# Values for all four partition groups in one transfer, and finished rows stored for two heads at once

## The chip, the cores and the metric

The kernel runs on one core of one Trainium2 chip. The metric is the device time of one execution in microseconds. One core has five engines with queues of their own: TensorE (PE; PEld is its weight load), VectorE (DVE), ScalarE (ACT), GpSimd (POOL) and SyncE (SP). SyncE computes nothing here; it waits on semaphores and issues transfers. 16 DMA engines carry all transfers, whichever engine issued them.

## The reference

Three steps stand one behind the other. The change lies in the first.

```python
def _attn_ref(q, k, v, w1, b1, w2):              # q, k, v: 4 batches, 8 heads, 576 positions, 64 wide
    scores = scale * np.matmul(q, k.transpose(0, 1, 3, 2))
    ...
    bias = np.maximum(x @ w1 + b1, 0.0) @ w2     # x from the distance of two positions
    scores = scores + bias.transpose(2, 0, 1)[None, :, :, :]
    attn = np.exp(scores - np.max(scores, axis=-1, keepdims=True))
    attn = attn / (np.sum(attn, axis=-1, keepdims=True) + 1e-09)
    return np.matmul(attn, v)

x = attn_out.transpose(0, 2, 1, 3).reshape(B * S, H * D)   # 2304 tokens of 512
x = _moe_ref(x=x, ...)     # every token through one of 8 experts: relu(x @ w1[e]) @ w2[e], times its gate
return _moe2_ref(x=x, ...) # max of three products and relu, then one last product
```

## The kernel before

**Units.** The four batches are two pairs. A unit is one head of one pair: `unit(it, u)` is head `it`, pair `u`, 16 units in all. In a unit, steps `s` = 0 to 4 go over the query tiles. TensorE makes scores in PSUM (`s_ps`, L635 and L643), VectorE adds the bias tile and takes the maximum (L779) and turns the exponentials (L791) that ScalarE makes (L833). TensorE multiplies the turned probabilities by the values (`values`, L679) into `o_ps`, turns the result (L695), ScalarE copies it to `x_tok`, and GpSimd scales it there by the sums (L564). The engines run the middle heads in a loop; VectorE and ScalarE have head 0 and head 7 written out, TensorE head 0.

**The values.** The value matmuls work in four groups of 32 partitions (`QUADRANTS`), and each group needs the same 32 rows of values in its own partitions. `v_raw[u]` has 128 partitions of 9216 bytes. `load_values` (L396 to L399) fills it with four transfers from the same 32 rows of the input, one for each group. There is one buffer for each pair, so `values_rows(it, u)` first waits until the value matmuls of `unit(it - 1, u)` are done (`o_filled`), and `values` on TensorE waits for `v_in[u]`.

**The rows.** `store_rows` (L372 to L375) writes the 64 columns of one head of one pair from `x_tok` to `x_dram` in HBM. That is 128 partitions x 9 tiles, each a run of 256 bytes. It waits for GpSimd's scaling (`x_scaled`). The rows are read by the experts' gathers (L1316), which wait until all stores are counted in `x_stored[u]`. `x_tok` keeps all heads beside each other, so a store frees nothing during the attention; behind it the area becomes the ring of expert weights.

**SyncE's order.** One queue, written out by hand. For each head `it`: five bias tiles for head `it` (each waits until VectorE has read the old tile), keys and queries of head `it + 1` for pair 0, a piece of expert weights (heads 1 to 4), values for pair 0, keys and queries for pair 1, a piece of weights, the store of head `it - 2` for pair 1, values for pair 1, the store of head `it - 1` for pair 0. Heads 5 and 6 are a loop on SyncE.

**What follows.** When the last units are done, the first weights, the tables of the routing and the expert weights are loaded, GpSimd gathers token rows, and 25 tiles of tokens go through the experts. The attention ends near 290 us.

Of the kernel before, what the change touches and what calls it, by code (L numbers as in the profile page):

```python
# [24 lines left out]
P = 128  # L25
BANK = 512
BATCH, HEADS, SEQ, DH = 4, 8, 576, 64
HIDDEN = 32
# [3 lines left out]
PAIRS = BATCH // 2  # L32
TILES = 2 * FULL + 1
# [5 lines left out]
EXPERTS = 8  # L39

GATE = 2 * EXPERTS
TURNED = GATE + P


# [186 lines left out]
KEY_BLOCKS = SEQ // HIDDEN  # L231
QUADRANTS = P // HIDDEN


def lay_out(inputs):

    arrays = {name: np.ascontiguousarray(inputs[name]) for name in _INS}

    def by_dimension(a):
        return a.reshape(PAIRS, 2, HEADS, SEQ, DH).transpose(0, 2, 1, 4, 3)

    turned = by_dimension(arrays["q"])
    queries = np.zeros((PAIRS, HEADS, 2, DH, FULL * P + 2 * REM), np.float32)
    queries[..., :FULL * P] = turned[..., :FULL * P]
    for b in range(2):  # L250
        queries[:, :, b, :, FULL * P + b * REM:FULL * P + (b + 1) * REM] = turned[:, :, b, :, FULL * P:]
    arrays["q"] = queries.reshape(PAIRS, HEADS, P, FULL * P + 2 * REM)
    arrays["k"] = np.ascontiguousarray(by_dimension(arrays["k"])).reshape(PAIRS, HEADS, P, SEQ)
    gate = np.zeros((2, DH, HEADS, 3, EXPERTS), np.float32)
    for b in range(2):
        gate[b, :, :, b, :] = gate[b, :, :, 2, :] = arrays["moe_w_gate"].reshape(HEADS, DH, EXPERTS).transpose(1, 0, 2)
    arrays["moe_w_gate"] = gate.reshape(P, HEADS, 3 * EXPERTS)
    values = arrays["v"].reshape(PAIRS, 2, HEADS, KEY_BLOCKS, HIDDEN, DH).transpose(0, 2, 4, 1, 3, 5)
    arrays["v"] = np.ascontiguousarray(values).reshape(PAIRS, HEADS, HIDDEN, 2 * KEY_BLOCKS * DH)
    return arrays  # L260


def build_attention(nc, sem, q, k, v, w1, b1, w2, bias_flat, identity_dram, routing, x_dram, x_stored, x_tok, x_tok_at, stage, early_weights, near_done, w2_done, first_weights, w1_done, stage_in, w_gate):
# [4 lines left out]
    with ExitStack() as ctx:  # L268
# [10 lines left out]

        turn_gate = sb("turn_gate", [P, HEADS, TURNED + EXPERTS])  # L280
        gate_w = sb("gate_w", [P, HEADS, GATE + EXPERTS])
        gate_raw = sb("gate_raw", [P, FULL, 2 * EXPERTS])
# [4 lines left out]
        v_raw = [sb(f"v_raw{u}", [P, 2, KEY_BLOCKS, DH]) for u in range(2)]  # L287
# [26 lines left out]
        q_in, k_in, v_in = sems("q_in", 2), sems("k_in", 2), sems("v_in", 2)  # L314
# [9 lines left out]
        EARLY_HEADS = len(early_weights) // 2  # L324
# [44 lines left out]

            return n + 2  # L370

        def store_rows(eng, it, u):  # L372
            eng.wait_ge(x_scaled, scaled(unit(it, u)))
            eng.dma_start(x_dram.rearrange("(t p) d -> p t d", p=P)[:, u * TILES:(u + 1) * TILES, bass.ds(it * DH, DH)],
                          x_tok[:, u * TILES:(u + 1) * TILES, bass.ds(it * DH, DH)]).then_inc(x_stored[u], 16)  # L375

        def token_bias(pool):

# [12 lines left out]
            pool.wait_ge(tok_bias_made, 4)  # L391
            nc.gpsimd.tensor_tensor(routing["logits"][:], bias_of[:, 0], bias_of[:, 1], ALU.add).then_inc(gate_added, 1)

        VALUE_LOADS = 16 * QUADRANTS

        def load_values(eng, it, u):  # L396
            rows = v[u, bass.ds(it, 1)].rearrange("a j x -> (a j) x")
            for a in range(QUADRANTS):
                eng.dma_start(v_raw[u][a * HIDDEN:(a + 1) * HIDDEN].rearrange("p b c d -> p (b c d)"), rows).then_inc(v_in[u], 16)  # L399

        def keys_queries(sp, it, u):
            if not (isinstance(it, int) and it == 0):
# [21 lines left out]

        x_ps, x_ps_shared = o_ps[:, :, 0:TURNED], o_ps[:, 0, TURNED:TURNED + P + EXPERTS]

# [23 lines left out]
        def sync_part(sp, later_loads):  # L450
            def bias_tile(it, t):
                rows = bias_flat[BIAS_ROWS:BIAS_ROWS + SEQ * BIAS_PITCH].rearrange("(i x) -> i x", x=BIAS_PITCH)
                if t < FULL:
                    sp.dma_start(bias[:, t, :], rows[t * P:(t + 1) * P, bass.ds(it * WIDE, SEQ)]).then_inc(bias_in[t], 16)
                else:
                    for half in range(2):
                        sp.dma_start(bias[half * REM:(half + 1) * REM, t, :],
                                     rows[t * P:SEQ, bass.ds(it * WIDE, SEQ)]).then_inc(bias_in[t], 16)

            def bias_rows(it):  # L460
                for t in range(JB):
                    if t < FULL:
                        sp.wait_ge(biased[1], FULL * unit(it - 1, 1) + (t + 1))
                    else:
                        sp.wait_ge(biased[0], STEPS * unit(it - 1, 1) + STEPS)
                    bias_tile(it, t)

            def after_step(sp, s):
                if s == -1:
                    keys_queries(sp, 0, 0)  # L470
                if s == 8:
                    sp.dma_start(gate_w[:], w_gate).then_inc(gate_w_in, 16)
                if s == 30:
                    keys_queries(sp, 0, 1)
                if s in BIAS_TILE_AT:
                    t = BIAS_TILE_AT[s]
                    steps = min((t + 1) * P, SEQ) // BIAS_ROWS
                    for r in range(BIAS_STAGES):
                        sp.wait_ge(bias_stored[r], 16 * stored_by(r, steps))
                    bias_tile(0, t)  # L480

            bias_sync(sp, after_step)

            def early_load(n):
                if n >= SHORT_RING:
                    sp.wait_ge(w2_done, n - SHORT_RING + 1)
                sp.dma_start(stage[:, n % SHORT_RING, :], early_weights[n][0]).then_inc(stage_in[n % SHORT_RING], 16)

            def values_rows(it, u):
                sp.wait_ge(o_filled, unit(it - 1, u) + 1)  # L490
                load_values(sp, it, u)

            for u in range(2):
                load_values(sp, 0, u)
                keys_queries(sp, 1, u)
                if u == 0:
                    sp.dma_start(turn_gate[:, 0, GATE:TURNED], identity_dram).then_inc(turn_gate_in, 16)
            for it in range(1, EARLY_HEADS + 1):
                bias_rows(it)
                keys_queries(sp, it + 1, 0)  # L500
                early_load(2 * it - 2)
                values_rows(it, 0)
                keys_queries(sp, it + 1, 1)
                early_load(2 * it - 1)
                if it > 1:
                    store_rows(sp, it - 2, 1)
                values_rows(it, 1)
                store_rows(sp, it - 1, 0)
            with sp.Fori(EARLY_HEADS + 1, HEADS - 1) as it:
                bias_rows(it)  # L510
                keys_queries(sp, it + 1, 0)
                values_rows(it, 0)
                keys_queries(sp, it + 1, 1)
                store_rows(sp, it - 2, 1)
                values_rows(it, 1)
                store_rows(sp, it - 1, 0)
            bias_rows(HEADS - 1)
            values_rows(HEADS - 1, 0)
            store_rows(sp, HEADS - 3, 1)
            values_rows(HEADS - 1, 1)  # L520
            store_rows(sp, HEADS - 2, 0)

            for n in range(SHORT_RING):
                sp.wait_ge(w2_done, SHORT_RING + n + 1)
                sp.dma_start(stage[:, n, :], first_weights[n][0]).then_inc(stage_in[n], 16)
            store_rows(sp, HEADS - 2, 1)
            store_rows(sp, HEADS - 1, 0)
            for n in range(SHORT_RING, HALF_LOADS):
                sp.wait_ge(w1_done, n - SHORT_RING + 1)
                sp.dma_start(stage[:, n % SHORT_RING, :], first_weights[n][0]).then_inc(stage_in[n % SHORT_RING], 16)  # L530
            later_loads(sp, o_filled)

        def gpsimd_part(pool):
# [57 lines left out]
            pool.wait_ge(gate_w_in, 16)  # L591
            nc.gpsimd.tensor_copy(turn_gate[:, :, 0:GATE], gate_w[:, :, 0:GATE])
            nc.gpsimd.tensor_copy(turn_gate[:, :, TURNED:], gate_w[:, :, GATE:])
            key_rests(1, 0)
# [518 lines left out]
def build_moe(nc, sem, w, inputs, x_tok, x_tok_at, stage, stage_in, x_dram, x_stored, x_rows, slots, slots_at, near_done, w1_done, w2_done, far,  # L1113
# [10 lines left out]
    with ExitStack() as ctx:  # L1124
# [54 lines left out]
        u = last("u", [P, 2, KF2, N_LAST], F32R)  # L1179
# [88 lines left out]
        def early_loads(sp, o_filled):  # L1268

            sp.wait_ge(o_filled, PAIRS * HEADS)  # L1270
            sp.dma_start(numbers[:], numbers_dram).then_inc(numbers_in, 16)
            sp.wait_ge(x_stored[0], 16 * HEADS)
            for n, (rows, _, _) in enumerate(half_group(1, 0)):
                sp.dma_start(raw(n, rows), rows).then_inc(chunk_in[n], 16)

        def sync_part(sp):
            sp.wait_ge(x_stored[1], 16 * HEADS)
            for n, (rows, _, _) in enumerate(half_group(1, 1)):
                sp.dma_start(raw(HALF_LOADS + n, rows), rows).then_inc(second_in[n], 16)

# [21 lines left out]
        def gpsimd_part(pool):  # L1302
# [15 lines left out]
                    .then_inc(x_in[r], 16)  # L1318

            for u in range(PAIRS):  # L1320
                pool.wait_ge(x_stored[u], 16 * HEADS)
            pool.wait_ge(source_done, 1)
            for t in range(UP_FRONT):
                if t == FREE_ROWS:
# [675 lines left out]
```

## Time and profile before

| | |
|---|---|
| median of 3 runs | 942.52 us (940.28 to 944.61) |
| the profiled execution | 940.05 us, its span 938.3 us |
| TensorE busy | 883.4 us, 94% of the span |
| VectorE, ScalarE, GpSimd busy | 535.4, 341.8 and 329.4 us |
| moved by SyncE's and ScalarE's queues | 74.04 MB and 30.56 MB |
| issues of values | 64 of 288 KB |
| stores of rows | 16 of 288 KB, one of them on ScalarE's queue |

Times of the profile count from the start of the span. L12 is line 12 of the kernel. Busy time of an engine leaves out its waits and its issuing of transfers. "Idle before" is the time that an engine stood still ahead of an instruction, with what released it; "issue" there means that the profile shows nothing it waited for. The DMA share is the mean busy share of the 16 DMA engines; it can come out slightly above 1 in a short stretch, since a packet is counted where it begins.

### The profile page before, as it was taken

To read this page: it belongs to the slowest core of one execution; us is meant where nothing else is said; L and a number is where in the kernel's file an instruction comes from. 1 tells how busy PE (TensorE), PEld (TensorE's weight loads), DVE (VectorE), ACT (ScalarE), POOL (GpSimd) and SP (SyncE) were. 2 spreads that over 40 slices of the span, in tenths; PEclk is the share of its full clock that TensorE was granted. 3 is DMA by queue.
4 is the path that set the end of the run, shared out by engine and by line. 5 is a ranking of instruction groups with operands and counts; after the bars stand their busy time and mean duration, and the time that the engine had idled before them with its cause. 6 is when DMAs were issued, how large, how long until landed. Compare 5 with 4: busy or idle time off the path is not lost.

```text
span 938.3 us, 24929 instructions
## 1 busy us (share of the span) xinstructions
PE 883.4 (94%) x9803; PEld 759.1 (81%) x9803; DVE 535.4 (57%) x1008; ACT 341.8 (36%) x750; POOL 329.4 (35%) x347
## 2 busy tenths in 40 slices
PE   6877899998998799999999999999999999999998
PEld 3456677777776588888888888889999999999997
DVE  7987889999995754444444764454424242323231
ACT  6975677787775233220002321242010101111000
POOL 0235545543431698540004662676210202010100
PEclk9978999999999899999999999999999999999999
DMA  4789688888775886530003551562110102000001
GB/s 156 268 237 250 182 202 228 219 228 227 183 179 188 286 270 208 168 112 24 23 23 101 160 189 48 161 194 104 57 45 12 57 1 68 1 34 1 34 1 34
DMA packets 70715, 121.13 MB, mean 129 GB/s; under 512 B 26648, under 2 KB 29992, under 8 KB 68600
## 3 DMA queue, kind: packets, MB, share of 16 engines
q1 hardware_dynamic: 46440, 74.04, 27.2%
q10 hardware_dynamic: 18784, 30.56, 10.9%
q0 software_dynamic: 5424, 15.58, 5.1%
q8 instruction: 49, 0.80, 0.4%
q14 instruction: 18, 0.15, 0.0%
HBM read 93.25 MB, written 26.90 MB: 128 GB/s over the span
## 4 chain that ended last, share of the span: by engine, by line
PE 73%; DVE 11%; issue 7%; POOL 3%; ACT 2%; DMA 1%; DVEq 1%; ACTq 0%; POOLq 0%
PE moe_banks L1577 24%; PE moe_banks L1498 14%; PE moe_banks L1532 13%; PE moe_banks L1594 8%; PE o_ps L679 5%; DVE hid L153 4%; DVE pT L791 3%; PE s_ps L643 3%; DVE probs L779 2%; PE moe_banks L1516 2%; POOL slots L1306 2%; PE moe_banks L1480 1%; DMA x_behind<-x_rows_by_tile,source 1%; ACT x_tok L874 1%; PE s_ps L635 1%
## 5 line engine op out<-in xcount | busy, mean ns | idle before, releaser
L1306 POOL TENSOR_TENSOR slots<-x_tok,slots 128x512 fp32r<-128x512 f32 (+1 forms) x116 | 140.8, 1253 | 152.7 <-ACT slots L1397 152.5
L1577 PE MATMUL moe_banks<-yT,slots 128*128 128x384 f32 x1080 | 193.1, 334 | 0.0
L1577 PEld LDWEIGHTS moe_banks<-yT,slots 128*128 128x128 f32 x1080 | 187.9, 188 | 0.5
L1397 ACT CAST slots<-x_tok 128x512 fp32r<-128x512 f32 (+1 forms) x116 | 67.7, 602 | 239.6 <-PE moe_banks L1498 124.2
L1498 PE MATMUL moe_banks<-slots,xT 128*128 x600 | 145.6, 399 | 0.6 <-issue 0.6
L1532 PE MATMUL moe_banks<-slots,hT 128*128 x600 | 140.4, 390 | 1.1 <-POOL slots L1306 0.6
L1532 PEld LDWEIGHTS moe_banks<-slots,hT 128*128 128x128 f32 x600 | 112.5, 188 | 25.0 <-issue 1.7
L1498 PEld LDWEIGHTS moe_banks<-slots,xT 128*128 128x128 f32 x600 | 112.4, 191 | 24.1 <-issue 1.0
L833 ACT ACTIVATE probs<-probs,negmax 128x576 f32<-128x576 f32 x144 | 111.1, 772 | 57.1 <-DVE negmax L779 55.9
L779 DVE CUSTOM_DVE_ANT_0 probs<-s_ps,bias 128x576 f32<-128x576 f32 x144 | 103.5, 752 | 23.0 <-PE s_ps L643 15.6
L679 PE MATMUL o_ps<-pT,v_raw 32*64 32x160 f32 (+1 forms) x4608 | 98.0, 295 | 13.2 <-issue 6.2
L791 DVE STREAM_TRANSPOSE pT<-probs 128x576 f32<-128x576 f32 x144 | 104.0, 757 | 0.0
L679 PEld LDWEIGHTS o_ps<-pT,v_raw 32*64 32x64 f32 x4608 | 79.1, 131 | 25.3 <-issue 23.7
L1830 DVE TENSOR_TENSOR best<-best,moe_banks 128x384 f32<-128x384 f32 x36 | 19.9, 554 | 132.0 <-PE moe_banks L1577 128.0
L1350 POOL DMA_INDIRECT out<-o,out_row_of x15 | 14.7, 982 | 198.7 <-ACT o L1435 198.7
L643 PE MATMUL s_ps<-kT,qT 64*128 64x288 f32 x720 | 65.8, 316 | 13.7 <-DVE negmax L779 12.1
L536 POOL TENSOR_TENSOR kT<-k_raw,kT 128x576 fp32r<-128x576 f32 x16 | 28.1, 1757 | 139.1 <-ACT kT L839 139.1
L1594 PE MATMUL moe_banks<-wo,u 128*128 128x512 f32 x324 | 76.5, 393 | 0.0
L643 PEld LDWEIGHTS s_ps<-kT,qT 64*128 64x128 f32 x720 | 51.5, 191 | 28.9 <-issue 14.6
L1428 ACT COPY best<-moe_banks 128x384 f32<-128x384 f32 x33 | 15.8, 479 | 152.8 <-PE moe_banks L1577 152.7
L1733 DVE COPY y<-moe_banks 128x512 f32<-128x512 f32 x25 | 17.3, 691 | 92.9 <-PE moe_banks L1532 92.9
L1594 PEld LDWEIGHTS moe_banks<-wo,u 128*128 128x128 f32 x324 | 60.1, 188 | 12.2
(186 smaller groups left out, 1015.6 us busy)
## 6 DMA issues: line engine op xcount, KB each, us to landing
x_tok<-in_moe_w ACTq DMA_DIRECT2D x96, 256.0 KB, 3.1
v_raw<-in_v SPq DMA_DIRECT2D x64, 288.0 KB, 5.5
bias_table<-staged SPq DMA_DIRECT2D x36, 296.0 KB, 3.1
bias<-bias_table SPq DMA_DIRECT2D x32, 288.0 KB, 5.5
result_rows<-y SPq DMA_DIRECT2D x25, 256.0 KB, 2.2
q_raw<-in_q SPq DMA_DIRECT2D x16, 320.0 KB, 3.8
k_raw<-in_k SPq DMA_DIRECT2D x16, 288.0 KB, 3.0
x_tok<-in_moe_w ACTq DMA_DIRECT2D x24, 192.0 KB, 2.5
```

The costliest lines, as they stand in the source:

```text
L153: last = nc.vector.tensor_scalar(hid[:, s % RING, q, 0:n], both[:, 0:n], scale[:, u:u + 1], nb1[:], ALU.mult, ALU.max)
L643: last = nc.tensor.matmul(s_ps[:, slot, half, 0:HALF], qT[u][a][lanes, s * P:(s + 1) * P], kT[u][c][lanes, keys], start=(n == 0), stop=ends)
L679: last = nc.tensor.matmul(o_ps[b * DH:(b + 1) * DH, a, columns], v_raw[u][lanes, b, c, :], pT[u][lanes, tiles, c * HIDDEN:(c + 1) * HIDDEN ...
L779: nc.vector.tensor_tensor_reduce(probs[:, step, b * SEQ:(b + 1) * SEQ].rearrange("p (a j) -> p a j", a=2), s_ps[:, slot, :, 0:HALF], bias[ ...
L791: nc.vector.transpose(pT[u][:, turned_tile(s, b), :], probs[:, step, b * SEQ:(b + 1) * SEQ]).then_inc(turned, 1)
L833: nc.scalar.activation(row, row, ACT.Exp, bias=negmax[:, 2 * step + b:2 * step + b + 1], scale=-1.0, accum_out=sums[:, u, tile:tile + 1]). ...
L1306: nc.gpsimd.tensor_tensor(rest, raw(n, rows), near.bitcast(F32), ALU.subtract).then_inc(part_done(e, part)[0], 1)
L1397: nc.scalar.copy(near, raw(n, rows)).then_inc(near_done, 1)
L1498: return nc.tensor.matmul(h_ps[:, side, :], xT[t % 2][:, a, d * P:(d + 1) * P], weights(parity, b, d * FF + side * BANK), start=first, sto ...
L1532: last = nc.tensor.matmul(y_ps, hT[:, a, f * P:(f + 1) * P], weights(parity, b, 2 * PER_W + f * MODEL), start=(f == 0 and n == 0), stop=(f ...
L1577: last = nc.tensor.matmul(u_ps[m], final_weight(far, slots, m, d, a, f), yT[:, c, d, :], start=(d == 0 and k == 0), stop=(d == KD - 1 and ...
L1594: last = nc.tensor.matmul(o_ps[j], u[:, c, f, j * P:(j + 1) * P], wo[:, a, f, :], start=(f == 0 and k == 0), stop=(f == KF2 - 1 and k == 2))
```

## The change

The input of values is laid out on the host with its 32 rows repeated four times, so that it has 128 rows for each pair and head. `load_values` then issues one transfer of 1152 KB over 128 partitions in place of four of 288 KB. The bytes moved into the core stay the same. `store_rows` can take two heads: for heads 0 to 5 it stores heads 0 and 1, 2 and 3, 4 and 5 together, in runs of 512 bytes; for pair 1 ahead of the values at odd `it`, for pair 0 behind them at even `it`. Heads 6 and 7 keep single stores. A pair's stores are five (`ROW_STORES`) in place of eight, and the waits count so. SyncE's loop over heads 5 and 6 is written out.

```diff
--- before.py
+++ after.py
@@ -39,6 +39,7 @@
 EXPERTS = 8
 
 GATE = 2 * EXPERTS
+ROW_STORES = HEADS // 2 + 1
 TURNED = GATE + P
 
 
@@ -256,7 +257,8 @@
         gate[b, :, :, b, :] = gate[b, :, :, 2, :] = arrays["moe_w_gate"].reshape(HEADS, DH, EXPERTS).transpose(1, 0, 2)
     arrays["moe_w_gate"] = gate.reshape(P, HEADS, 3 * EXPERTS)
     values = arrays["v"].reshape(PAIRS, 2, HEADS, KEY_BLOCKS, HIDDEN, DH).transpose(0, 2, 4, 1, 3, 5)
-    arrays["v"] = np.ascontiguousarray(values).reshape(PAIRS, HEADS, HIDDEN, 2 * KEY_BLOCKS * DH)
+    values = np.ascontiguousarray(values).reshape(PAIRS, HEADS, HIDDEN, 2 * KEY_BLOCKS * DH)
+    arrays["v"] = np.tile(values, (1, 1, QUADRANTS, 1))
     return arrays
 
 
@@ -369,10 +371,12 @@
 
             return n + 2
 
-        def store_rows(eng, it, u):
+        def store_rows(eng, it, u, heads=1):
+
             eng.wait_ge(x_scaled, scaled(unit(it, u)))
-            eng.dma_start(x_dram.rearrange("(t p) d -> p t d", p=P)[:, u * TILES:(u + 1) * TILES, bass.ds(it * DH, DH)],
-                          x_tok[:, u * TILES:(u + 1) * TILES, bass.ds(it * DH, DH)]).then_inc(x_stored[u], 16)
+            columns = slice((it + 1 - heads) * DH, (it + 1) * DH)
+            eng.dma_start(x_dram.rearrange("(t p) d -> p t d", p=P)[:, u * TILES:(u + 1) * TILES, columns],
+                          x_tok[:, u * TILES:(u + 1) * TILES, columns]).then_inc(x_stored[u], 16)
 
         def token_bias(pool):
 
@@ -391,12 +395,11 @@
             pool.wait_ge(tok_bias_made, 4)
             nc.gpsimd.tensor_tensor(routing["logits"][:], bias_of[:, 0], bias_of[:, 1], ALU.add).then_inc(gate_added, 1)
 
-        VALUE_LOADS = 16 * QUADRANTS
+        VALUE_LOADS = 16
 
         def load_values(eng, it, u):
-            rows = v[u, bass.ds(it, 1)].rearrange("a j x -> (a j) x")
-            for a in range(QUADRANTS):
-                eng.dma_start(v_raw[u][a * HIDDEN:(a + 1) * HIDDEN].rearrange("p b c d -> p (b c d)"), rows).then_inc(v_in[u], 16)
+            rows = v[u, bass.ds(it, 1)].rearrange("a p x -> (a p) x")
+            eng.dma_start(v_raw[u][:].rearrange("p b c d -> p (b c d)"), rows).then_inc(v_in[u], 16)
 
         def keys_queries(sp, it, u):
             if not (isinstance(it, int) and it == 0):
@@ -502,21 +505,24 @@
                 values_rows(it, 0)
                 keys_queries(sp, it + 1, 1)
                 early_load(2 * it - 1)
-                if it > 1:
-                    store_rows(sp, it - 2, 1)
+                if it % 2 and it > 1:
+                    store_rows(sp, it - 2, 1, 2)
                 values_rows(it, 1)
-                store_rows(sp, it - 1, 0)
-            with sp.Fori(EARLY_HEADS + 1, HEADS - 1) as it:
+                if it % 2 == 0:
+                    store_rows(sp, it - 1, 0, 2)
+            for it in range(EARLY_HEADS + 1, HEADS - 1):
                 bias_rows(it)
                 keys_queries(sp, it + 1, 0)
                 values_rows(it, 0)
                 keys_queries(sp, it + 1, 1)
-                store_rows(sp, it - 2, 1)
+                if it % 2:
+                    store_rows(sp, it - 2, 1, 2)
                 values_rows(it, 1)
-                store_rows(sp, it - 1, 0)
+                if it % 2 == 0:
+                    store_rows(sp, it - 1, 0, 2)
             bias_rows(HEADS - 1)
             values_rows(HEADS - 1, 0)
-            store_rows(sp, HEADS - 3, 1)
+            store_rows(sp, HEADS - 3, 1, 2)
             values_rows(HEADS - 1, 1)
             store_rows(sp, HEADS - 2, 0)
 
@@ -1269,12 +1275,12 @@
 
             sp.wait_ge(o_filled, PAIRS * HEADS)
             sp.dma_start(numbers[:], numbers_dram).then_inc(numbers_in, 16)
-            sp.wait_ge(x_stored[0], 16 * HEADS)
+            sp.wait_ge(x_stored[0], 16 * ROW_STORES)
             for n, (rows, _, _) in enumerate(half_group(1, 0)):
                 sp.dma_start(raw(n, rows), rows).then_inc(chunk_in[n], 16)
 
         def sync_part(sp):
-            sp.wait_ge(x_stored[1], 16 * HEADS)
+            sp.wait_ge(x_stored[1], 16 * ROW_STORES)
             for n, (rows, _, _) in enumerate(half_group(1, 1)):
                 sp.dma_start(raw(HALF_LOADS + n, rows), rows).then_inc(second_in[n], 16)
 
@@ -1318,7 +1324,7 @@
                     .then_inc(x_in[r], 16)
 
             for u in range(PAIRS):
-                pool.wait_ge(x_stored[u], 16 * HEADS)
+                pool.wait_ge(x_stored[u], 16 * ROW_STORES)
             pool.wait_ge(source_done, 1)
             for t in range(UP_FRONT):
                 if t == FREE_ROWS:
```

## Rows read from the trace of the kernel before

**Rows 1.** The page's part 2, 40 equal slices, busy tenths: TensorE and DMA engines.

```profile
PE   6877899998998799999999999999999999999998
...
DMA  4789688888775886530003551562110102000001
```

**Rows 2.** Chain of waits over 0 to 450 us: shares by line, then start, length, what.

```profile
by line: issue 14.3%; PE moe_banks L1498 14.1%; PE moe_banks L1532 12.2%; PE o_ps L679 10.3%; DVE hid L153 8.8%; DVE pT L791 7.2%; PE s_ps L643 6.9%; DVE probs L779 4.4%; PE moe_banks L1516 2.2%; DMA x_behind<-x_rows_by_tile,source 1.7%; AC
...
179.37 1.62 PE o_ps L679 x58
```

**Rows 3.** Table by stretch, one attention unit each; last columns: TensorE clock, DMA share, GB/s.

```profile
138.11:152.01 13.90, 12.41 (x352) 10.23 (x353) 12.76 (x30) 10.69 (x30) 7.53 (x9) 1.00 0.91 252
...
152.01:165.49 13.48, 12.40 (x353) 10.24 (x353) 12.78 (x30) 10.70 (x30) 7.53 (x9) 1.00 0.79 196
...
165.49:179.37 13.88, 12.41 (x352) 10.23 (x353) 12.76 (x30) 10.69 (x30) 7.51 (x9) 1.00 0.95 264
...
206.73:220.23 13.50, 12.42 (x353) 10.26 (x353) 12.78 (x30) 10.71 (x30) 5.01 (x7) 1.00 0.66 162
...
247.60:261.11 13.51, 12.41 (x353) 10.24 (x353) 12.78 (x30) 10.70 (x30) 5.02 (x7) 1.00 0.83 220
```

**Rows 4.** SyncE's own waits, 100 to 320 us: total, times, longest.

```profile
SPq L404 <- POOL qT L540: 39.4, 5, 8.1
SPq L399 <- PE o_ps L679: 30.7, 13, 11.2
```

**Rows 5.** Timeline of SyncE's queue, steady attention: start, length, issue.

```profile
161.13 1.72 SPq L399 DMA_DIRECT2D v_raw<-in_v  x4
162.89 0.42 SPq L374 DMA_DIRECT2D x_rows_by_tile<-x_tok  x1
163.36 6.75 SPq L454 DMA_DIRECT2D bias<-bias_table  x4
```

**Rows 6.** DMA issues, whole span: size of each, median us from issue to landing.

```profile
v_raw<-in_v SPq DMA_DIRECT2D x64, 288.0 KB, 5.5
...
k_raw<-in_k SPq DMA_DIRECT2D x16, 288.0 KB, 3.0
...
x_rows_by_tile<-x_tok SPq DMA_DIRECT2D x15, 288.0 KB, 6.1
```

**Rows 7.** Timeline of TensorE, before the steady units: matmuls behind a stall, [idle before].

```profile
82.68 1.04 PE L679 MATMUL o_ps<-pT,v_raw 32*64 32x160 f32 x38 [2.17 <-issue]
...
98.88 0.53 PE L679 MATMUL o_ps<-pT,v_raw 32*64 32x160 f32 x15 [1.95 <-issue]
...
115.70 1.06 PE L679 MATMUL o_ps<-pT,v_raw 32*64 32x128 f32 x45 [1.16 <-issue]
```

**Rows 8.** Table by stretch, those three stalls; last columns as in rows 3.

```profile
80.52:82.68 2.16, 0.00 (x0) 0.00 (x0) 2.16 (x6) 1.62 (x4) 1.39 (x2) 1.00 1.08 313
96.93:98.88 1.95, 0.00 (x1) 0.00 (x1) 1.65 (x4) 1.28 (x4) 1.87 (x5) 1.00 0.03 14
114.55:115.70 1.15, 0.00 (x0) 0.00 (x0) 1.15 (x4) 0.42 (x1) 1.07 (x3) 1.00 0.78 261
```

**Rows 9.** Chain of waits behind the attention: start, length, what.

```profile
306.81 7.82 DMA x_behind<-x_rows_by_tile,source
...
315.79 7.66 PE moe_banks L1498 x24
...
338.50 5.50 PE moe_banks L1498 x24
```

**Rows 10.** Table by stretch, those slow matmuls; last columns as in rows 3.

```profile
316.00:318.00 2.00, 2.00 (x6) 1.59 (x5) 1.97 (x4) 0.71 (x2) 0.00 (x1) 0.50 1.04 415
```

**Rows 11.** DMA issues of the stretch 163.3 to 163.9 us, to landing.

```profile
bias<-bias_table SPq DMA_DIRECT2D x1, 288.0 KB, 7.2
```

**Rows 12.** Timeline of VectorE at a step to the next head.

```profile
173.31 0.76 DVE L779 CUSTOM_DVE_ANT_0 probs<-s_ps,bias 128x576 f32<-128x576 f32 x1 [0.20 <-DVE pT L791]
```

**Rows 13.** The page's part 2, count of DMA packets by size.

```profile
DMA packets 70715, 121.13 MB, mean 129 GB/s; under 512 B 26648, under 2 KB 29992, under 8 KB 68600
```

## The prediction

> **What bounds the kernel now.** I read the slices of the page first [rows 1]. For the first third of the span, where the attention runs, the DMA engines are busy seven to nine tenths of the time; after that they are mostly idle. So if transfers limit anything, they do so in the attention, and all that the change touches is there. A high share alone does not tell whether anyone waits, so the chain of waits over the first 450 us comes next [rows 2]. In its list by line stand TensorE, VectorE and "issue"; the only transfer in it is the gather of token rows behind the attention. No load of values, keys, queries or bias tiles and no store is on it.
>
> Then one period of the steady attention, cut into single units (a unit is one head of one pair of batches) [rows 3]. TensorE is busy 12.4 us of each, VectorE 12.8. The units of one kind last 13.48 and 13.50 us, at a DMA share of 0.79 and of 0.66. Those of the other kind last 13.90 and 13.88 us at 0.91 and 0.95, and one such unit at 0.83, the last, only 13.51. A unit therefore does not get longer when the queue has a fifth more to do. It is a ring of score matmul, bias and maximum on VectorE, exponential, transposition and value matmul, and its length is theirs. The 0.4 us between the kinds goes with the place: the long kind holds the step from one head to the next, where the engines close a loop, and the last of the row, which is short, is the step into the head that VectorE and ScalarE run behind their loop. I take it as the loop's, and keep the other reading as a bound.
>
> SyncE, whose instructions the change shortens, stands waiting itself: for GpSimd's query rests before it loads new keys, 39.4 us, and for the value matmuls before it loads new values, 30.7 us [rows 4].
>
> **Fewer issues on SyncE.** Four issues of values take 1.72 us, 0.43 each [rows 5]. One in their place saves 1.29 us for each of 16 units, 20.6 us of SyncE in all. Behind them in the same queue come a store and the five bias tiles of the next head; they go out up to 1.3 us sooner. SyncE's time is covered by its own waits of [rows 4]; were they gone, those 20 us would count only for what waits for its loads. Writing its last two loop rounds out adds no DMA and leaves every wait where it was. The code becomes longer by two heads' worth of issues, read while SyncE waits. I put both at 0.
>
> **One transfer of values in place of four.** A quarter of 288 KB over 32 partitions lands, in the median, 5.5 us after its issue, keys of the same size over 128 partitions 3.0 us [rows 6]. The four of a unit end about 1.72 + 5.5 = 7.2 us after the first issue. The one transfer of 1152 KB should lie between 3.0 us (all four at the price of one keys load) and 7.2 us (nothing gained but the issues); I take 5, as both sides' rows are of the same memory and the bytes do not shrink. Who waits? The values issued at 161.13 us feed the value matmuls of the unit that begins at 179.37 us [rows 2, 5]: 18.2 us, of which 7.2 are used. Shorter by 2 us, the transfer is 2 us more idle: 0 at either end of the range.
>
> **Stores of two heads at once.** The 12 single stores of heads 0 to 5 become six, of 576 KB in 512-byte runs, and four single ones stay. A store of 288 KB lands after 6.1 us [rows 6], most of it spent behind the values issued just before it. The double one has as many runs, so it can cost as little as one store or as much as two; between the ends I take nearer to one, as the run count stays. Nobody reads these rows before the last head's own stores have landed, and those stay as they are. Direct price 0. What it can do is stand in the way: at the even heads it is queued ahead of the next head's bias tiles (the slower rival).
>
> **Relief for others on the same DMA engines.** This is the only term that could reach the path. In steady units it is 0 by [rows 3]; if instead the 0.4 us between the kinds were the queue's, at most five long units would give back 5 x 0.38 = 1.9 us, which I keep as a bound. Before the steady state, TensorE stands still three times in the middle of value matmuls, for 2.17, 1.95 and 1.16 us, and waits for nothing that the profile shows [rows 7]. One explanation would be its own program being loaded past a full queue. But the table of exactly those stretches [rows 8] shows a share of 1.08 in the first and of 0.03 in the second: with idle DMA engines the stall is 1.95 us, with full ones 2.16. Relief is worth the difference, 0.2 us, once; the third, at 0.78, is already shorter. Bound on the other side: both stalls that stand at a busy queue vanish, 2.16 + 1.15 = 3.3 us.
>
> **Behind the attention.** The first gathers land after 7.82 us in the chain, and right behind them 24 matmuls take 7.66 us where 24 of a later tile take 5.50 [rows 9]: the granted clock is 0.50 there, the lower level of 1.2 GHz [rows 10], after TensorE had waited for the gathers. The change moves nothing there: the loads and the stores of head 7 ahead of the gathers keep their order, sizes and waits. If the gather came at another moment the lower clock might be missed, or come twice: 7.66 - 5.50 = 2.2 us to either side. Central value 0.
>
> **Sum.** 0 + 0 + 0 - 0.2 + 0: the profiled execution of 940.05 us becomes about 939.8. It stands 2.5 us under the median of the runs shown, 942.52, which itself spans 940.28 to 944.61; so the median becomes 942.3 us. About 0.5%, or 4.7 us, is what a measurement of this kernel can tell from no change, and the sum is far inside it.
>
> **Rivals.** *Faster: the queue sets the pace after all.* The share of 0.8 to 0.95 in the attention speaks for it, and the bounds give its price: 1.9 + 3.3 = 5.2 us, 937.3 us. Against it: units of equal length at different shares, and a stall as long without traffic as with it. The Trainium skill, "SBUF — State Buffer", section "Summary: rules for kernel authors", advises exactly this for a DMA-bound transfer: 128 partitions, one DMA and not several; read that way, the kernel ought to get faster. The rows do not bear out its condition here, since no engine waits for the transfers. Chance 0.15.
>
> *Slower: the double store makes a bias tile late.* The first bias tile of a head has the thinnest margin of all loads: issued at 163.36 us, landed 7.2 us later at 170.6, and read by VectorE at 173.31 [rows 5, 11, 12]; 2.7 us are left. At the even heads 576 KB instead of 288 KB now stand before it. VectorE would wait in front of its maximum, and TensorE's next scores, ScalarE's exponential and the whole ring behind it. It decides when the tile is later by more than 2.7 us; three heads are concerned, so to lose 4.8 us each must overrun its margin by 1.6 us, a tile 4.3 us later than now. That gives 947.3 us. Against it: a whole store costs 6.1 us with all its queueing, its second half thus hardly 4, and the values ahead of it give back 1.3 us of issue and some of the transfer. Chance 0.09.
>
> *The change does not do what it says.* Four quarters may already keep all DMA engines busy, so that one transfer takes as long as the four together; the share in the units then stays, and the time is that of before, 942.5 us. For it: bytes and rows read are the same. Against it: 5.5 against 3.0 us for equal bytes. On this point the Trainium skill, "SBUF — State Buffer", section "Door 1: The DMA port swizzle", says that 32 partitions reach only eight of the sixteen ports and gives 189 GB/s against 328 GB/s over 128 partitions at 1 MiB; by that the 1.18 MB of a unit would go from 6.2 to 3.6 us, an estimate from the page. The two landings point the same way. Chance 0.14.
>
> **How the numbers follow.** Forecast (real relief of the queue, hidden) 0.62, the faster case 0.15, the slower one 0.09, no effect on the transfers 0.14. Within 0.5%: 0.62 + 0.14 = 0.76; faster by more 0.15; slower by more 0.09. The range reaches down to the faster case, 942.5 - 5.2 = 937.3, and up by the one clock period that could be added, 942.5 + 2.2 = 944.7; the slower case stays outside with less than 1 in 10.
>
> **What the profile after should show.** 16 issues of values of 1152 KB and 9 stores on SyncE's queue, six of them of 576 KB. Packets under 512 B, 26648 now [rows 13], should fall by the 12 stores' 12 x 128 x 9 = 13824 runs and by the end packets of the issues that are gone. The DMA share of the units of [rows 3] falls, while their lengths stay at 13.5 and 13.9 us: that is the test of the main step. If the long units shrink toward 13.5, the 0.4 us were the queue's. The stalls of [rows 7] should stay near 2 us; if they are gone, the relief term was mis-sized. A VectorE wait for a bias tile at the head steps would prove the slower rival. The prediction is wrong if a unit's length moves at all with the share.

## The result: 936.72 us against 942.34 us

The changed kernel takes 936.72 us in the median of 6 runs (934.92 to 938.74), the kernel before 942.34 us (940.28 to 944.61, 6 runs). The ratio is 0.9932 with a 95% interval of 0.9912 to 0.9951: 5.6 us or 0.7% faster. That lies 0.6 us below the range of the prediction.

The page of the changed kernel first, its DMA engines in 40 slices, the packets and SyncE's queue:

```profile
DMA  4777577567656887430004562562110102000001
...
DMA packets 62939, 121.13 MB, mean 130 GB/s; under 512 B 11960, under 2 KB 22216, under 8 KB 60824
...
q1 hardware_dynamic: 38664, 74.04, 23.8%
```

Beside [rows 1] the slices of the attention, the third to the twelfth, fall from 6 to 9 tenths to 5 to 7 with the same bytes moved. Packets under 512 B fall from 26648 to 11960 [rows 13]. The difference is 14688: the 13824 runs of the twelve single stores and 864 more, which is 16 for each of the 54 issues that are gone.

The issues of the changed kernel, with the size of one and the median time to landing:

```profile
v_raw<-in_v SPq DMA_DIRECT2D x16, 1152.0 KB, 6.6
...
bias<-bias_table SPq DMA_DIRECT2D x32, 288.0 KB, 4.5
...
x_rows_by_tile<-x_tok SPq DMA_DIRECT2D x6, 576.0 KB, 7.4
```

1152 KB of values land after 6.6 us, where the four quarters needed about 7.2; the 3.6 us of the prediction's estimate were not reached. The steady units, by the same table as [rows 3]:

```profile
134.95:148.85 13.90, 12.40 (x352) 10.23 (x353) 12.76 (x30) 10.70 (x30) 7.53 (x9) 1.00 0.84 274
148.85:162.34 13.49, 12.42 (x352) 10.26 (x353) 12.77 (x30) 10.70 (x30) 7.55 (x9) 1.00 0.64 218
162.34:176.22 13.88, 12.41 (x353) 10.24 (x353) 12.77 (x30) 10.71 (x30) 7.52 (x9) 1.00 0.73 245
203.58:217.07 13.49, 12.41 (x353) 10.24 (x353) 12.78 (x30) 10.70 (x30) 5.01 (x7) 1.00 0.58 177
```

The DMA shares are 0.84, 0.64, 0.73 and 0.58 where they were 0.91, 0.79, 0.95 and 0.66, and the lengths are 13.90, 13.49, 13.88 and 13.49 us, as they were to 0.02 us. Nothing was gained here. The gain stands ahead of these units. In TensorE's timeline of the changed kernel, 75 to 126 us, one group of value matmuls alone stands behind a stall for which the profile shows no cause ("issue"):

```profile
97.71 0.53 PE L685 MATMUL o_ps<-pT,v_raw 32*64 32x160 f32 x15 [0.95 <-issue]
```

One such stall is left, of 0.95 us; the kernel before has 2.17, 1.95 and 1.16 us [rows 7] and one of 0.20 us. The steady units therefore begin earlier: a unit's first value matmuls start at 121.46 us in place of 124.61. That is less than the 4.5 us that these stalls lost: in this execution the attention's first value matmul came 0.84 us later than in the one before (76.92 against 76.08 us), and the rest is not divided. At the first expert matmuls behind the gathers the lead is 315.79 - 312.47 = 3.32 us:

```profile
303.68 7.63 DMA x_behind<-x_rows_by_tile,source
...
312.47 7.61 PE moe_banks L1504 x24
```

The gather of 7.63 us and the slow matmuls of 7.61 us are those of [rows 9]. From there to the end the lead stays; the spans are 938.3 and 934.8 us. This one pair of profiles shows 3.5 us of the 5.6, since the profiled execution of before, 940.05 us, was faster than all six of its timed runs. Its mean granted clock of TensorE was 0.987, as in the changed kernel; over 24 more runs of the kernel before the middle value is 0.985. The 0.002 are 1.9 us in 940, an estimate, and would cover most of what is missing.

### The profile page after: what moved, and what is told of

It reads as the page before. It is cut to its first block, busy times and chain, and to the rows that moved or that the text cites. A ratio compares the mean times of both kernels' runs of the same rounds, so it can differ in the third digit from the quotient of the medians.

```text
span 934.8 us, 24784 instructions
## 1 busy us (share of the span) xinstructions
PE 883.0 (94%) x9803; PEld 760.0 (81%) x9803; DVE 536.1 (57%) x1008; ACT 341.7 (37%) x750; POOL 329.7 (35%) x347
## 2 busy tenths in 40 slices
DMA packets 62939, 121.13 MB, mean 130 GB/s; under 512 B 11960, under 2 KB 22216, under 8 KB 60824
## 4 chain that ended last, share of the span: by engine, by line
PE 73%; issue 7%; DVE 7%; ACT 5%; DMA 3%; POOL 3%; DVEq 1%; ACTq 0%; SPq 0%; POOLq 0%
PE moe_banks L1583 24%; PE moe_banks L1504 14%; PE moe_banks L1538 13%; PE moe_banks L1600 8%; PE o_ps L685 4%; DVE pT L797 4%; PE s_ps L649 3%; PE moe_banks L1522 2%; POOL slots L1312 2%; DVE probs L785 2%; DMA bias_table<-staged 2%; ACT staged L185 2%; PE moe_banks L1486 1%; ACT hid L177 1%; DMA x_behind<-x_rows_by_tile,source 1%
## 5 line engine op out<-in xcount | busy, mean ns | idle before, releaser
L649 PE MATMUL s_ps<-kT,qT 64*128 64x288 f32 x720 | 66.5, 319 | 14.3 <-DVE negmax L785 13.3
```

Source lines behind the costliest of these rows:

```text
L649: last = nc.tensor.matmul(s_ps[:, slot, half, 0:HALF], qT[u][a][lanes, s * P:(s + 1) * P], kT[u][c][lanes, keys], start=(n == 0), stop=ends)
```

## The experiments

**Three theories of the place.** Theory 1: TensorE passes through its code for the first time in heads 0 and 1; the code is loaded by the same 16 DMA engines, comes late behind the values, and the one transfer clears the way. Theory 2: the stores, or SyncE's written-out loop, bring the gain. Theory 3: the relief counts a little at every head.

All ratios are to the kernel before, measured beside each run. Values alone, with the input laid out as in the change, single stores and SyncE's loop as before:

```diff
-            for a in range(QUADRANTS):
-                eng.dma_start(v_raw[u][a * HIDDEN:(a + 1) * HIDDEN]..., rows).then_inc(v_in[u], 16)
+            eng.dma_start(v_raw[u][:].rearrange("p b c d -> p (b c d)"), rows).then_inc(v_in[u], 16)
```

> Only the values in one transfer; single stores and SyncE's loop as before. Theory 1 (TensorE's first pass through its code stands still because its code comes late behind the values' transfers): nearly the whole gain, ratio 0.992 to 0.996, and the stalls in the middle of value matmuls before 125 us shrink from about 5.9 us in sum to under 2.5. Theory 2 (the stores or SyncE's written-out loop bring the gain): ratio 0.998 to 1.002.

Measured: 938.1 us, ratio 0.9937 (0.9915 to 0.996). TensorE's waits, 75 to 126 us (in total, times, longest), hold a single one without a cause, in front of a score matmul:

```profile
PE s_ps L643 <- issue: 0.4, 1, 0.4
```

Stores alone, with the written-out loop:

```diff
-            with sp.Fori(EARLY_HEADS + 1, HEADS - 1) as it:
+            for it in range(EARLY_HEADS + 1, HEADS - 1):
...
-                store_rows(sp, it - 1, 0)
+                if it % 2 == 0:
+                    store_rows(sp, it - 1, 0, 2)
```

> Only the stores of two heads and SyncE's written-out loop; four transfers of values as before. Theory 1: ratio 0.998 to 1.002, stalls as before, above 4 us in sum. Theory 2: ratio 0.992 to 0.996.

Measured: 944.21 us, ratio 1.0006 (0.999 to 1.0022). The stalls are back, 6.7 us in sum, in TensorE's timeline:

```profile
84.24 1.04 PE L685 MATMUL o_ps<-pT,v_raw 32*64 32x160 f32 x38 [1.94 <-issue]
...
101.86 0.53 PE L685 MATMUL o_ps<-pT,v_raw 32*64 32x160 f32 x15 [3.37 <-issue]
...
119.75 1.07 PE L685 MATMUL o_ps<-pT,v_raw 32*64 32x128 f32 x45 [1.43 <-issue]
```

They stand where [rows 7] has them: in front of groups of 38, 15 and 45 matmuls. The same instructions are late each time, whatever the moment. Theory 2 falls.

One transfer for three heads only, and the complement. SyncE's loop is written out in both, since the head must be known there; the run before shows that this alone gains nothing:

```diff
+        ONE_TRANSFER = (0, 1, 2)          # the complement: (3, 4, 5, 6, 7)
...
+            if isinstance(it, int) and it in ONE_TRANSFER:
+                eng.dma_start(v_raw[u][:]..., rows).then_inc(v_in[u], 16 * QUADRANTS)
+                return
```

> One transfer of values for heads 0, 1 and 2 alone, four for heads 3 to 7; single stores. Theory 1: the same gain as with all heads, ratio 0.992 to 0.996, since TensorE passes through new code in heads 0 and 1 only. Theory 3 (the queue's relief counts a little at every head): three eighths of the gain, ratio about 0.9975.

> The complement: four transfers of values for heads 0 to 2, one for heads 3 to 7. Theory 1: no gain, ratio 0.998 to 1.002, and stalls above 4 us in sum. Theory 3: five eighths of the gain, ratio about 0.996.

Measured: heads 0 to 2 alone 937.12 us, ratio 0.9931 (0.9908 to 0.9954), the whole gain. Heads 3 to 7 alone 943.64 us, ratio 0.9999 (0.9985 to 1.0013), none. Theory 3 falls too. The stalls go with the time: 0.4 us in front of value matmuls in the first and 3.9 us in the second, just under the 4 that were expected. TensorE's waits of the first kernel, then the timeline of the second:

```profile
PE o_ps L684 <- issue: 0.4, 1, 0.4
PE s_ps L648 <- issue: 0.4, 1, 0.4
```

```profile
84.18 1.04 PE L684 MATMUL o_ps<-pT,v_raw 32*64 32x160 f32 x38 [1.26 <-issue]
...
100.36 0.53 PE L684 MATMUL o_ps<-pT,v_raw 32*64 32x160 f32 x15 [1.78 <-issue]
...
117.87 1.06 PE L684 MATMUL o_ps<-pT,v_raw 32*64 32x128 f32 x45 [0.87 <-issue]
```

**Is it the code?** The kernel before and the changed one, both with TensorE's loop over the heads written out, so that no head finds its code there already:

```diff
-            with pe.Fori(1, HEADS) as it:
+            for it in range(1, HEADS):
                 head(it, False)
```

> The kernel before with TensorE's loop over heads 1 to 7 written out, so that TensorE runs through new code in every head; nothing else changed. Theory 1 (its code comes late behind the values' transfers): stalls in the middle of value matmuls in every head, 2 to 4 us in each of heads 2 to 7, the kernel 10 to 25 us slower, ratio 1.010 to 1.027, and code packets on the instruction queue between 125 and 260 us. Theory 4 (the stalls belong to the start of the attention, whatever the code): no stalls behind 125 us, ratio 0.996 to 1.002.

> The changed kernel with TensorE's loop written out in the same way. Theory 1: few or no stalls in the middle of value matmuls, 0 to 1 us a head, so the distance to the other written-out kernel is three times that of the change or more, 12 to 25 us; against the kernel before a ratio of 0.990 to 1.000. Theory 4: the same distance as the change has, 5 to 6 us.

Measured: 969.18 us, ratio 1.0256 (1.0235 to 1.0278), and 952.56 us, 1.0099 (1.0081 to 1.0117). The distance is 16.6 us, three times that of the change: theory 1 had said 12 to 25, theory 4 (the start of the attention as the cause, whatever the code) 5 to 6. The first of the two has 23 packets on the instruction queue q8 between 125 and 260 us, where the looped kernels have none on that queue, and stalls of the same kind:

```profile
q8 instruction: 23, 0.38, 1.2%
```

```profile
146.41 2.39 PE L679 MATMUL o_ps<-pT,v_raw 32*64 32x160 f32 x50 [3.19 <-issue]
...
165.03 1.16 PE L679 MATMUL o_ps<-pT,v_raw 32*64 32x160 f32 x21 [1.77 <-issue]
...
243.53 0.62 PE L679 MATMUL o_ps<-pT,v_raw 32*64 32x128 f32 x4 [2.54 <-issue]
```

The second has 26 such packets and, in TensorE's waits of the same stretch, 1.7 us of such stalls in place of 11.3:

```profile
PE o_ps L685 <- issue: 1.7, 3, 1.2
```

```profile
PE o_ps L679 <- issue: 11.3, 6, 3.2
```

For the second kernel's level the expectation was wrong: 0.990 to 1.000 was expected and 1.0099 came. Its span is 13.3 us longer than the changed kernel's. From 75 to 300 us its stalls in front of value matmuls sum to 5.2 us in place of 1.9, and its mean granted clock is 0.982 in place of 0.987, about 4.7 us in 948 (an estimate); some 5 us stay open. For the first kernel, whose span is 30.2 us longer than that of the kernel before, the same two terms are 18.2 in place of 6.2 us and 0.976 in place of 0.987, about 10.6 us; again some of it stays open.

The trace also times the code blocks themselves. Writing out TensorE's loop and nothing else raises the packets of queue q8 over the whole span from 49 to 82 (the pages' part 3, kernel before and written out), so these carry TensorE's code:

```profile
q8 instruction: 49, 0.80, 0.4%
q8 instruction: 82, 1.34, 0.6%
```

One of them begins near the middle stall. The first line is the kernel before, 96 to 97 us, the second the changed kernel, 95 to 96 us:

```profile
q8 instruction: 1, 0.02, 8.8%
q8 instruction: 1, 0.02, 6.4%
```

8.8% of 16 engines in one microsecond are 1.41 us. In the kernel before the packet begins at 96.28 us and ends at 97.69, and TensorE goes on at 98.88, 1.19 us later; in the changed kernel it ends at 96.36 us, and TensorE goes on 1.35 us later. This is so throughout: the twelve profiles hold 46 such stalls in front of value matmuls between 75 and 300 us, and each ends 1.2 to 1.6 us behind the end of a packet on q8. The three stalls of the kernel before are 768 of TensorE's matmuls and weight loads apart, and in the two written-out kernels all 16 lie at multiples of 256 from these places. The wait of 0.4 us in front of a score matmul, which several of the kernels have, is something else: it ends 2.8 to 3.0 us behind such a packet, and its cause stays open.

TensorE's own progress tells how late the block comes. The packet for the middle stall begins 127 matmuls and weight loads ahead of the place in the changed kernel, and 35 ahead of it in the kernel before.

**What of the one transfer counts?** Four transfers over 32 partitions that read four different copies, and four over all partitions with a quarter of the columns each:

```diff
-                eng.dma_start(v_raw[u][a * HIDDEN:(a + 1) * HIDDEN]..., rows[0:HIDDEN]).then_inc(v_in[u], 16)
+                eng.dma_start(v_raw[u][a * HIDDEN:(a + 1) * HIDDEN]..., rows[a * HIDDEN:(a + 1) * HIDDEN])...   # copies
+                eng.dma_start(whole[:, a * n:(a + 1) * n], rows[:, a * n:(a + 1) * n])...                        # columns
```

> Four transfers of values over 32 partitions each, as before, but each reads another of the four copies. If reading the same rows four times was what cost: ratio 0.992 to 0.996 and no stalls. If the spread over few partitions costs: ratio 0.998 to 1.002, stalls above 4 us in sum.

> Four transfers of values, each over all 128 partitions and a quarter of the columns (2304 bytes of each row): as many issues as before, the spread of the change. If the spread over partitions is what counts: ratio 0.992 to 0.996, stalls under 2.5 us in sum. If the number of issues counts: ratio 0.998 to 1.002, stalls above 4 us.

Measured: copies 944.36 us, ratio 1.0002 (0.9988 to 1.0016); columns 938.15 us, 0.9945 (0.993 to 0.996). TensorE's waits, 75 to 126 us, of the first and of the second:

```profile
PE o_ps L684 <- issue: 4.9, 3, 2.5
```

```profile
PE o_ps L685 <- issue: 0.6, 1, 0.6
PE s_ps L649 <- issue: 0.4, 1, 0.4
```

It is the spread over the partitions, not the number of issues and not the reading of the same rows. Four such transfers land after 5.6 us in the median over 32 partitions each, and after 4.2 us over 128.

**One unit alone, and other traffic in its place.** First the kernel before with one transfer for a single unit:

```diff
+        ONE_TRANSFER = ((1, 0),)
...
+            if isinstance(it, int) and (it, u) in ONE_TRANSFER:
```

> The kernel before with one transfer of values for a single unit, head 1 of pair 0, issued near 89 us; four transfers for all others. Theory 1: of the three stalls before 125 us, near 82, 98 and 116 us, the middle one shrinks to under 1 us and the two others stay at 0.8 us or more each; ratio 0.997 to 1.000. A cause that works on the whole stretch at once (the start of the span, the layout of the input in HBM): all three stay or all three shrink.

Measured: 940.96 us, ratio 0.9961 (0.9946 to 0.9976), a little more gain than expected. In TensorE's timeline the middle stall is gone and the outer two are there, the first shorter than the 2.17 us of [rows 7]; in the profiles of kernels with the same traffic at that place it varies from 1.0 to 2.3 us:

```profile
84.07 1.04 PE L684 MATMUL o_ps<-pT,v_raw 32*64 32x160 f32 x38 [1.03 <-issue]
...
114.44 1.07 PE L684 MATMUL o_ps<-pT,v_raw 32*64 32x128 f32 x45 [0.78 <-issue]
```

Then the changed kernel with two transfers from HBM to HBM more:

```diff
             eng.dma_start(v_raw[u][:].rearrange("p b c d -> p (b c d)"), rows).then_inc(v_in[u], 16)
+            if isinstance(it, int) and (it, u) == (1, 0):
+                for n in range(EXTRA):
+                    eng.dma_start(aside[n], rows).then_inc(aside_in, 16)
```

> The changed kernel with two more transfers of 1152 KB from HBM to HBM behind the values of head 1 of pair 0, issued near 89 us, which nobody waits for until the attention ends; they touch no partition of SBUF. If busy DMA engines are enough to make TensorE's code late: a stall of 1.9 us or more in the middle of the value matmuls near 97 us, or one near 102 us, in sum over 2.5 us before 125 us. If it takes transfers into few partitions: stalls as in the changed kernel, at most 1.2 us in sum.

Measured: 941.72 us, ratio 0.9972 (0.9958 to 0.9986) to the kernel before, so, by the middle values, more than half of the gain is lost again through two transfers that no instruction of the attention needs. The timeline of TensorE, and the table by stretch (last columns as in [rows 3]):

```profile
100.63 0.53 PE L692 MATMUL o_ps<-pT,v_raw 32*64 32x160 f32 x15 [3.26 <-issue]
...
107.12 1.03 PE L692 MATMUL o_ps<-pT,v_raw 32*64 32x128 f32 x35 [0.46 <-issue]
```

```profile
95.00:97.00 2.00, 2.00 (x77) 1.83 (x77) 1.78 (x5) 1.87 (x5) 1.36 (x2) 1.00 0.96 359
97.00:99.00 2.00, 0.37 (x19) 0.21 (x3) 2.00 (x4) 1.63 (x4) 2.00 (x4) 1.00 0.96 404
99.00:102.00 3.00, 1.37 (x21) 1.05 (x20) 0.02 (x1) 0.00 (x0) 2.84 (x5) 1.00 0.95 366
102.00:106.00 4.00, 4.00 (x90) 3.21 (x92) 2.29 (x5) 0.87 (x2) 1.16 (x1) 0.57 0.57 199
```

The stall is before the same 15 matmuls, 3.26 us long, with the DMA engines busy throughout. The code packet begins at 98.31 us, 0.94 us after TensorE has come to a stop, and TensorE goes on 1.37 us behind its end. Behind the stall the granted clock is 0.57 for a stretch, so 1.2 GHz for most of it; this stall cost more than its length. Busy engines are enough; transfers into few partitions are only one way to keep them busy.

## Why the prediction was wrong

The direction was right and the size was not: -0.2 us was forecast, far inside what a measurement can tell from no change, and -5.6 us measured. Point by point:

- *Fewer issues on SyncE: 0.* Right. Four issues over all partitions gain as much (0.9945, the interval overlaps the change's).
- *One transfer of values: its shorter landing is hidden.* Right in itself; it lands after 6.6 us, between the bounds, where 5 was taken. No value matmul waited for values before or after.
- *Stores of two heads: 0.* Right, 1.0006 alone.
- *Steady units: 0.* Right. The shares fell by 0.07 to 0.22 and the lengths stayed to 0.02 us. The 0.4 us between the two kinds are not the queue's: the long kind is still 13.88 us at a share of 0.73.
- *Relief for others on the same DMA engines: 0.2 us.* This step failed. It was the term that could reach the path, its explanation was named there, and the wrong reading of [rows 8] set it aside; the sign set for the error came, as two of the three stalls of [rows 7] are gone and the middle one is half as long. The second stall has a DMA share of 0.03, and I concluded that it would be as long without traffic. The traffic that delayed it had just ended. The table of the kernel before for the same place, and some us ahead of it:

```profile
92.00:95.00 3.00, 2.59 (x96) 2.16 (x94) 3.00 (x8) 2.96 (x10) 0.58 (x1) 1.00 1.11 237
95.00:97.00 2.00, 1.93 (x75) 1.59 (x72) 1.76 (x4) 1.83 (x5) 1.36 (x2) 1.00 0.51 104
97.00:99.00 2.00, 0.12 (x8) 0.12 (x14) 1.58 (x4) 1.21 (x4) 1.92 (x6) 1.00 0.02 9
```

The engines are full up to 95 us, at 0.51 to 97, and idle while TensorE stands still, from 96.93 to 98.88 us. The packet with the code began at 96.28 us, when the share had fallen to 0.24 for 96 to 97 us, and landed 0.76 us into the stall. The block was held up before the stall, not in it. The trace does not show when it was asked for; that all kernels ask at the same place in the code is argued. That earlier traffic decides is shown, by the single unit and by the added transfers.
- *The bound on the other side* was 3.3 us, from the two stalls with busy engines. The stall with idle engines belonged in it as well: 2.16 + 1.95 + 1.15 = 5.3 us, with 0.2 us more in front of another group. And the clock was not in it at all. In the profiled execution of before it stays at 1.00 behind all three stalls, so [rows 8] could not show it; with only the later heads in one transfer it is 0.60 from 102 to 106 us, behind a stall of 1.78 us.
- *Behind the attention: 0.* Right; the gather takes 7.63 us in place of 7.82, the slow matmuls 7.61 in place of 7.66.
- *The faster rival* came, but its price (937.3 us forecast, 936.72 measured) is so near by luck: 1.9 of its 5.2 us were to come from the steady units, which gave nothing, and the other 3.3 left out the middle stall, which did shrink. The Trainium skill, "SBUF — State Buffer", section "Summary: rules for kernel authors", the rule cited there, asks for 128 partitions and one DMA for a DMA-bound transfer. The runs bear out the 128 partitions; the one DMA showed no worth of its own, as four over all partitions gained as much (0.9945). What waited for the DMA engines was TensorE's code and not a reader of the values. The slower rival's bias tile has the opposite sign: these tiles land in 4.5 us in place of 5.5, and VectorE's waits during the attention show none for them. That the transfers might not get cheaper fell with the shares.

## What to carry to other kernels

A stall of TensorE in the middle of a run of matmuls, with no semaphore behind it and always before the same instruction, points to a late code block. Look whether a packet of the instruction queue lands shortly before the stall ends, and read the DMA share of the microseconds ahead of the stall, not of the stall itself. Where an engine passes through code for the first time, keep bulk traffic away or make it short: spread it over all partitions. And a transfer that nobody waits for can still cost time through what it stands in front of.

## What the runs showed of the hardware that was not expected

The loop over the heads needs no code packets once it has run (none on queue q8 from 125 to 260 us); written out, it takes 23 in that stretch, 0.38 MB or about 16 KB each, and the kernel loses 2.6%. The changed kernel loses 1.7% by it, from a ratio of 0.9932 to 1.0099. The Trainium skill, "Runtime: NRT & Kernel Launch", section "Instruction fetch mechanics", says that each engine's instruction memory is refilled in blocks of 16 KiB by a DMA queue that its sequencer drives; the size of the packets agrees. It calls the cost mostly hidden and says that kernels prefer full unrolling where possible. The rows here differ on both: stalls of 1 to 3 us in front of first-pass code when the DMA engines are or have just been full, and losses of 2.6% and 1.7% for the unrolled kernels.

When a code packet that TensorE stands still for has landed, TensorE still takes 1.2 to 1.6 us to go on, in all 46 stalls.

Quarters over 32 partitions keep the engines busier than columns over 128 for the same bytes (SyncE's transfers take 80.6% against 69.2% of the 16 engines' time from 125 to 260 us), and with them the stalls of the attention's start differ: 4.9 us in sum in front of value matmuls for the copies over 32 partitions against 0.6 us for the columns.
